# Inverting the first group's 32x32 systems in two 16x16 halves, with gate folding between the joins

## The diff under test

For group 0 alone, each 32x32 block is taken as two 16x16 blocks on its diagonal. GpSimd masks only these, VectorE inverts both halves together (`fold_halves`, `rows_of_halves`) and puts them into a cleared 32x32 block (`place_halves`). The corner below, which joins the two halves, is computed by TensorE in three sets of products: `crossing_products` and `row_products` of 128 each (32 units, four row blocks), with 16 columns, and `factor_products` of 64. ScalarE evicts the first with the scale minus one on the lower rows and zero on the upper; VectorE adds the others to what it has placed. The Gram blocks are kept in `own_grams` by one more copy on ScalarE. `warm_products` is gone; `fold` is cut in pieces of 1, 3, 1, 1 and 2 of the eight columns, which stand between the other products. The keys of group 1 are loaded ahead of the output weights, the masking of the scores goes ahead of the joins, the gate's columns are scaled on VectorE, and `solve(0, 0)` goes ahead of `solve(0, 1)`.

```diff
 PT = KP[:, :, S0:W3]
+HB = BL // 2
+halves = Tm[:, 480:480 + BL * HB]
+own_grams = St[:].rearrange("p s b a d -> p (s b a d)")[:, 0:NU * BL].rearrange("p (u j) -> p u j", j=BL)
+crossing = QG[:, 0:NU * BL].rearrange("p (u j) -> p u j", j=BL)
 w_out_t_sb = XE[:, 0:KD * FF].rearrange("p (c f) -> p c f", c=KD)
...
 blocks_at = PS[:, 0:2, :].rearrange("p k (u j) -> p (k u) j", j=BL)
+def halves_at(b):
+    return PS[:, b, :].rearrange("p (u k) -> p u k", k=HB)
...
         load_half(sp, QT, qt, 0, 0, ld_qt)
+        load_half(sp, KT[1], kt, 1, 0, ld_kt[1])
         sp.wait_ge(kk, 4)
         sp.dma_start(w_raw[:, :, 0:DM], w_out.rearrange("(k p) n -> p k n", p=P)).then_inc(ld_wo, 16)
-        load_half(sp, KT[1], kt, 1, 0, ld_kt[1])
         sp.dma_start(bet[1][:], beta[1]).then_inc(ld_bet[1], 16)
...
         pool.memset(zero[:], 0.0).then_inc(zero_ready, 1)
+        pool.memset(Tw[:, 0:BL * BL], 0.0).then_inc(t_clear, 1)
+        pool.memset(crossing[:, :, HB:BL], 0.0).then_inc(cross_clear, 1)
...
+        def strictly_lower_halves():
+            pool.wait_ge(e_as, 1)
+            for h in range(2):
+                of = slice(h * HB, (h + 1) * HB)
+                last = pool.affine_select(out=halves[:, h * HB * HB:(h + 1) * HB * HB].rearrange("p (i j) -> p i j", j=HB), in_=As[:, of, of], compare_op=ALU.is_gt, fill=0.0, base=0, pattern=[[1, HB], [-1, HB]], channel_multiplier=0)
+            last.then_inc(below, 1)
         def strictly_lower(g):
             pool.wait_ge(e_as, g + 1)
-            if g:
-                pool.wait_ge(td_ready, g)
-                pool.wait_ge(z_tt, g)
+            pool.wait_ge(td_ready, g)
+            pool.wait_ge(z_tt, g)
             pool.affine_select(out=Ts, in_=As[:], compare_op=ALU.is_gt, fill=0.0, base=0, pattern=[[1, BL], [-1, BL]], channel_multiplier=0).then_inc(below, 1)
-        strictly_lower(0)
+        strictly_lower_halves()
         pool.wait_ge(consts2, 4)
...
+        def keep_grams():
+            act.wait_ge(e_as, 1)
+            act.activation(own_grams, grams_at(0)[:, :, 0:BL], ACT.Copy).then_inc(e_gd, 1)
+        def crossing_part():
+            act.wait_ge(q_cross, 4)
+            act.wait_ge(lower_half, 1)
+            act.activation(crossing[:, :, 0:HB], halves_at(0), ACT.Copy, scale=low_half[:, P // BL:P // BL + 1]).then_inc(e_cross, 1)
         def lower_rows(g):
             act.wait_ge(td_ready, g + 1)
-            for c in range(1 if g < 2 else 2):
-                b = block(2 * c + 1)
-                last = act.activation(TT64[b, :, 1], TT64[b, :, 0], ACT.Copy)
+            if g == 0:
+                for c in range(2):
+                    b = block(2 * c + 1)
+                    last = act.activation(TT64[b, :, 1, 0:HB], TT64[b, :, 0, 0:HB], ACT.Copy)
+            else:
+                for c in range(1 if g < 2 else 2):
+                    b = block(2 * c + 1)
+                    last = act.activation(TT64[b, :, 1], TT64[b, :, 0], ACT.Copy)
             last.then_inc(e_tb, 1)
...
-        def fold():
+        def scale_w_out():
             last.then_inc(wscaled, 1)
-            act.wait_ge(wfold, 1)
-            for k in range(KF):
-                last = act.activation(w_raw[:, k, DM:RW], PS[:, 2, k * E:(k + 1) * E], ACT.Copy, scale=gl[:, k:k + 1])
-            last.then_inc(wfolded, 1)
+        def w_out_high():
             act.wait_ge(wscaled, 1)
+            act.activation(w_out_h[:, :, 0:DM], w_raw[:, :, 0:DM], ACT.Copy)
+        def w_gate_high():
             act.wait_ge(wfolded, 1)
-            act.activation(w_out_h[:], w_raw[:], ACT.Copy).then_inc(w_hi, 1)
+            act.activation(w_out_h[:, :, DM:RW], w_raw[:, :, DM:RW], ACT.Copy).then_inc(w_hi, 1)
...
         first_kt(act, 1)
         act.wait_ge(q_clear, 1)
         load_half(act, QT, qt, 0, 1, ld_qt)
+        load_half(act, KT[1], kt, 1, 1, ld_kt[1])
         odd_blocks(0)
         roots(0)
         cross_blocks(0)
+        keep_grams()
         take_scores(0)
-        load_half(act, KT[1], kt, 1, 1, ld_kt[1])
-        fold()
         odd_blocks(1)
+        scale_w_out()
+        crossing_part()
         lower_rows(0)
+        w_out_high()
         between(0)
         lower_block(0)
+        w_gate_high()
         roots(1)
         cross_blocks(1)
         for g in range(GROUPS):
...
+        def lower_of_halves():
+            rows = halves.rearrange("p (r j) -> p r j", j=HB)
+            dve.wait_ge(below, 1)
+            link(dve.scalar_tensor_tensor(rows, rows, -1.0, gamT[:, :].unsqueeze(2).to_broadcast([P, BL, HB]), ALU.mult, ALU.mult))
+        def fold_halves(l):
+            nb = HB // ST
+            rows = halves.rearrange("p (r b l) -> p r b l", b=nb, l=ST)
+            w = [P, HB, nb, l]
+            t = Tm[:, 0:BL * nb * l].rearrange("p (r b m) -> p r b m", b=nb, m=l)
+            for h in range(2):
+                r = slice(h * HB, (h + 1) * HB)
+                at = 480 + h * HB * HB
+                of = Tm[:, at:at + nb * ST * (HB + 1)].rearrange("p (b s) -> p b s", s=ST * (HB + 1))
+                last = dve.tensor_tensor(t[:, r], rows[:, r, :, l:l + 1].to_broadcast(w), of[:, :, l * HB:l * HB + l].unsqueeze(1).to_broadcast(w), ALU.mult)
+            link(last)
+            link(dve.tensor_tensor(rows[:, :, :, 0:l], rows[:, :, :, 0:l], t, ALU.add))
+        def rows_of_halves(b):
+            j = ST * b
+            n = HB - 1 - j
+            both = halves.rearrange("p (h i j) -> p h i j", h=2, j=HB)
+            w = [P, n, ST, j]
+            t = Tm[:, 0:2 * n * ST * j].rearrange("p (r l k) -> p r l k", l=ST, k=j)
+            for h in range(2):
+                last = dve.tensor_tensor(t[:, h * n:(h + 1) * n], both[:, h, j + 1:HB, j:j + ST].unsqueeze(3).to_broadcast(w), both[:, h, j:j + ST, 0:j].unsqueeze(1).to_broadcast(w), ALU.mult)
+            link(last)
+            link(dve.tensor_tensor(t[:, :, 0:2], t[:, :, 0:2], t[:, :, 2:4], ALU.add))
+            sums = Tm[:, 0:2 * n * ST * j].rearrange("p (h i l k) -> p h i l k", h=2, l=ST, k=j)
+            for l in range(2):
+                link(dve.tensor_tensor(both[:, :, j + 1:HB, 0:j], both[:, :, j + 1:HB, 0:j], sums[:, :, :, l], ALU.add))
+        def place_halves():
+            both = halves.rearrange("p (h i j) -> p h i j", h=2, j=HB)
+            to = Tw[:, :].rearrange("p (h s) -> p h s", h=2)[:, :, 0:HB * BL].rearrange("p h (i j) -> p h i j", j=BL)[:, :, :, 0:HB]
+            dve.wait_ge(t_clear, 1)
+            link(dve.tensor_tensor(to, both, gamT[:, :].rearrange("p (h j) -> p h j", h=2).unsqueeze(2).to_broadcast([P, 2, HB, HB]), ALU.mult))
+            link(dve.tensor_copy(Tw[:, 0:BL * BL:BL + 1], gamT[:, :]))
+            dve.transpose(T1u[:].rearrange("p u j -> p j u"), Ts.rearrange("p i j -> p j i")).then_inc(t_ready, 1)
+        def crossing_factor():
+            dve.wait_ge(q_factor, 2)
+            dve.tensor_tensor(T1u[:, :, 0:HB], T1u[:, :, 0:HB], halves_at(1), ALU.add).then_inc(d_factor, 1)
+        def crossing_rows():
+            dve.wait_ge(q_rows, 4)
+            for q in (3, 1):
+                last = dve.tensor_tensor(TT64[block(q), :, 1, HB:BL], TT64[block(q), :, 0, HB:BL], halves_at(3)[block(q)], ALU.add)
+            last.then_inc(d_tb, 1)
+            for q in (2, 0):
+                dve.tensor_tensor(TT64[block(q), :, 0, HB:BL], TT64[block(q), :, 0, HB:BL], halves_at(3)[block(q)], ALU.add)
+        def gates_of_w_out():
+            dve.wait_ge(wfold, 1)
+            dve.wait_ge(ld_wo, 32)
+            dve.tensor_tensor(w_raw[:, :, DM:RW], PS[:, 2, 0:KF * E].rearrange("p (k e) -> p k e", e=E), gl[:, :].unsqueeze(2).to_broadcast([P, KF, E]), ALU.mult).then_inc(wfolded, 1)
         def lower(g):
...
         scales(0)
-        lower(0)
+        lower_of_halves()
         for l in range(ST - 1, 0, -1):
-            fold_steps(l)
-        for b in range(1, BL // ST):
-            rows_of_t(b)
-            if b == 6:
-                dve.sem_inc(rows_near, 1)
-        place_factors(0)
+            fold_halves(l)
+        for b in range(1, HB // ST):
+            rows_of_halves(b)
+        place_halves()
         place_rows(0)
-        lower_rows(0)
+        mask_first()
+        crossing_factor()
         scale_v(0)
+        crossing_rows()
         systems(1)
         lower_block(0)
+        gates_of_w_out()
...
     def _(pe):
-        def warm_products(n):
-            for i in range(n):
-                pe.matmul(PS[:, 3, 0:P], ident[:], zero[:, 0:P], start=True, stop=True)
-        def fold():
+        def fold(a, b):
             pe.wait_ge(ld_wt, 32)
-            pe.wait_ge(e_as, 1)
+            pe.wait_ge(e_gd, 1)
             pe.wait_ge(e_gx, 1)
-            for k in range(KF):
+            for k in range(a, b):
                 for c in range(KD):
                     last = pe.matmul(PS[:, 2, k * E:(k + 1) * E], w_out_t_sb[:, c, k * P:(k + 1) * P], wg[:, c, :], start=(c == 0), stop=(c == KD - 1))
-            last.then_inc(wfold, 1)
+            if b == KF:
```

(58 more changed lines are left out.)

## What the kernel has to compute

```python
def _attn_ref(q, k, v, beta):
    k_n = k / (np.linalg.norm(k, axis=-1, keepdims=True) + 1e-06)
    state = np.zeros((B, H, D, D))
    for t in range(S):
        kt, vt, bt = k_n[:, :, t], v[:, :, t], beta[:, :, t, None]
        y[:, :, t] = np.einsum('bhd,bhde->bhe', q[:, :, t], state)
        v_old = np.einsum('bhde,bhd->bhe', state, kt)
        state = state + bt[:, :, :, None] * np.einsum('bhd,bhe->bhde', kt, vt - v_old)
    return y

def _moe_ref(x, w_in, w_out, g_ln):
    h = x @ w_in
    e = np.exp(h - np.max(h, axis=-1, keepdims=True))
    solu = h * e / (np.sum(e, axis=-1, keepdims=True) + 1e-09)
    mu, var = solu.mean(-1, keepdims=True), solu.var(-1, keepdims=True)
    return ((solu - mu) / np.sqrt(var + 1e-06) * g_ln) @ w_out      # 1536 tokens, 384 -> 1024 -> 384

# then: logits = x @ w_gate, top expert of 8 per token, relu(x @ w1[e]) @ w2[e], times the gate's weight
```

## Where the time went without the edit

| | before |
|---|---|
| median of 3 runs | 420.1 us |
| lowest to highest | 417.97 to 420.78 us |
| profiled execution, its time and span | 419.16 us, 417.4 us |
| mean granted TensorE clock | 0.988 |
| busy share of the span: TensorE, VectorE, ScalarE, GpSimd | 93%, 73%, 54%, 16% |
| chain that ended last: TensorE, VectorE | 77%, 15% |
| Gram products of group 1 (L1498): start, time | 27.88 us, 3.69 us |
| second join's products (L1536): start, time | 42.87 us, 2.46 us |
| w_gate and w_out_t landed, first product of the fold | 16.06 us |
| 15 to 40 us: TensorE, VectorE, ScalarE busy; DMA share | 20.31, 23.58, 11.88 us; 1.03 |

### Its profile

How to read it: one execution, slowest core, us unless ns; L and a number is a source line. 1 busy time by engine, 2 the same in 40 slices (tenths; PEclk the granted TensorE clock), 3 DMA queues, 4 the chain that set the end, 5 groups by cost and what they waited for, 6 DMA issues and landing times.

```text
span 417.4 us, 13171 instructions
## 1 busy us (share of the span) xinstructions
PE 387.2 (93%) x5501; PEld 368.3 (88%) x5502; DVE 304.7 (73%) x602; ACT 226.9 (54%) x409; POOL 66.2 (16%) x80
## 2 busy tenths in 40 slices
PE   3887998999999999999999989999999999999991
PEld 3787897889888889999878989999999999999991
DVE  5899898799986969944249877869487494628650
ACT  2546643778322366551147842858668584629550
POOL 3100300000200000010030004414245234110211
PEclk9999999999999999999999996999999999999998
DMA  6998003961000390100139411283755827180000
GB/s 159 315 217 226 4 5 81 211 243 38 22 24 6 76 204 24 41 22 24 41 97 397 170 40 42 63 307 115 268 196 195 320 79 293 42 316 4 27 2 27
DMA packets 25574, 52.00 MB, mean 125 GB/s; under 512 B 4468, under 2 KB 19120, under 8 KB 25040
## 3 DMA queue, kind: packets, MB, share of 16 engines
q1 hardware_dynamic: 21216, 44.95, 34.4%
q0 software_dynamic: 3136, 4.73, 3.7%
q10 hardware_dynamic: 1168, 1.52, 1.7%
HBM read 44.30 MB, written 9.44 MB: 129 GB/s over the span
## 4 chain that ended last, share of the span: by engine, by line
PE 77%; DVE 15%; issue 4%; ACT 2%; POOL 0%; DVEq 0%; POOLq 0%; ACTq 0%
PE PS L571 11%; PE PS L573 11%; PE PS L572 11%; PE PS L1697 8%; PE PS L1744 3%; PE PS L1754 3%; PE PS L1745 3%; PE PS L1603 3%; PE PS L1616 3%; PE PS L1551 2%; PE PS L1577 2%; PE PS L1591 2%; PE PS L1709 2%; PE PS L1563 2%; PE PS L548 2%
## 5 line engine op out<-in xcount | busy, mean ns | idle before, releaser
L571 PE MATMUL PS<-xTh,w1h 128*128 128x224 f32 (+3 forms) x198 | 55.7, 281 | 0.6 <-DVE hTl L480 0.6
L573 PE MATMUL PS<-xTh,w1l 128*128 128x224 f32 (+3 forms) x198 | 55.5, 280 | 0.0
L572 PE MATMUL PS<-xTl,w1h 128*128 128x224 f32 (+3 forms) x198 | 55.5, 280 | 0.0
L1697 PE MATMUL PS<-w_in_h,mlpT 128*128 128x512 f32 x144 | 46.2, 394 | 0.4 <-issue 0.4
L571 PE MATMUL PS<-w2h,hTh 128*128 128x384 f32 x136 | 46.1, 339 | 0.0
L573 PE MATMUL PS<-w2h,hTl 128*128 128x384 f32 x136 | 45.5, 335 | 0.0
L572 PE MATMUL PS<-w2l,hTh 128*128 128x384 f32 x136 | 45.4, 334 | 0.0
L480 DVE SCALAR_TENSOR_TENSOR hTl<-PS,hTh 128x384 fp32r<-128x384 f32 x64 | 35.4, 552 | 4.7 <-ACT hTh L378 4.7
L571 PEld LDWEIGHTS PS<-xTh,w1h 128*128 128x128 f32 x198 | 37.9, 191 | 1.0 <-DVE hTl L480 1.0
L506 POOL DMA_INDIRECT out<-yo,oiu x24 | 24.0, 1000 | 92.5 <-ACT yo L389 84.6
L573 PEld LDWEIGHTS PS<-xTh,w1l 128*128 128x128 f32 x198 | 37.9, 192 | 0.0
(11 more groups left out here) (194 smaller groups left out, 905.2 us busy)
## 6 DMA issues: line engine op xcount, KB each, us to landing
w1r<-w SPq DMA_DIRECT2D x8, 1536.0 KB, 6.5
w2r<-w SPq DMA_DIRECT2D x8, 1536.0 KB
KP<-kv SPq DMA_DIRECT2D x3, 1536.0 KB, 11.5
out<-zero SPq DMA_DIRECT2D x12, 192.0 KB, 3.9
x<-rowst SPq DMA_DIRECT2D x12, 192.0 KB, 1.9
QT<-qt SPq DMA_DIRECT2D x5, 384.0 KB, 6.2
yx<-yx SPq DMA_DIRECT2D x12, 144.0 KB
XE<-w_out_t SPq DMA_DIRECT2D x1, 1536.0 KB, 6.5
```

The lines of the kernel that those rows point to most:

```text
L571: pe.matmul(out_ap, lhs[0], rhs[0], start=first, stop=False)
L572: pe.matmul(out_ap, lhs[0], rhs[1], start=False, stop=False)
L573: return pe.matmul(out_ap, lhs[1], rhs[0], start=False, stop=final)
L1697: last = pe.matmul(PS[:, h_bank(g, n) + s, :], mlpT[:, n, x, c, :], w[:, c, o], start=(c == 0 and j == 0), stop=(c == KD - 1 and j == 2))
```

## Timing with the edit

Run time went up by 5.0%.

| | before | changed |
|---|---|---|
| median of 10 runs each | 420.44 us | 440.62 us |
| lowest to highest | 417.67 to 425.31 us | 437.81 to 445.02 us |
| ratio to before, 95% interval | | 1.0498 [1.0454, 1.0542] |
| profiled execution: its span | 417.4 us | 437.3 us |
| TensorE instructions (matmul, weight load) | 5501, 5502 | 6097, 6098 |

A forecast was written before the change was run, and what follows sets the result against it. VectorE bound the kernel before the first solve; after the change TensorE would, with ScalarE a second floor. A solve about 1.3 us earlier and up to 1 us from VectorE gave 418.2 us, range 415.2 to 421.0.

The forecast's parts named there:

- VectorE's gain of some 13.5 us: Before the first solve: halved inversion brings T1u near 25 us, some 13.5 us earlier, most of it not collected.
- TensorE becomes the bound: Before the first solve: with VectorE's chain cut, TensorE's fold, Gram products, joins and 640 new matmul instructions set the time.
- The 36 to 41 us that it gives as its sum: TensorE's sum before the first solve, with score wait and small gaps; the solve then starts between 43.5 and 47.5 us.
- VectorE's inversion in 9.5 us in place of 23.2: Inversion before T1u's transpose: half the elements and three steps in place of seven, but two instructions for each product.
- The fold's weights at about 16 us: Start of TensorE's work: the fold cannot begin before its weights land, about 16 us; the fold itself takes 10.41 us.
- New products at 8.5 to 17 ns a pair, 6.6 to 11 us: 640 new TensorE products before the solve: 11 us at the first join's 17 ns, 6.6 us if narrow ones cost half.
- The joins at 2.2 and 2.4 us: TensorE's two joins before the first solve, counted in its sum at 2.2 and 2.4 us.
- an unlikely case with 422.5 us in all: Strongest opposing case: loads delay fold and scaling 2 us, new products cost full 17 ns, idle TensorE loses clock; 422.5 us.
- ScalarE as a second floor near 46 us: Before the first solve: scaling ends at 30.5 us, then crossing eviction, factors, rows, two joins, three fold pieces: near 46 us.
- VectorE's freed time worth up to 1 us behind the solve: Beyond the earlier solve, up to 1 us gained from VectorE, which has the mask behind it.

## Looking back

### Why the prediction was wrong

The prediction was 418.2 us, 415.2 to 421.0; the kernel took 440.62 us. It said that VectorE's gain of some 13.5 us would mostly not be collected, because TensorE becomes the bound, and put TensorE's work from the landing of the fold's weights at 16 us to the first solve at a sum that ended between 43.5 and 47.5 us. The bound was right and the sum was wrong: the solve starts at 61.8 us. The 36 to 41 us that it gives as its sum do not follow from the terms that it names: 10.4, 3.7, 4.6 and 6.6 to 11 us are 25 to 30 us, which from 16 us end at 41 to 46 us, and some 2 us of waits make 43.5 to 47.5.

**Main cause.** The change gives TensorE 640 more pairs of weight load and matmul, 14 to 28 ns each when they run, in the one stretch where everything waits for TensorE. With these sets cut to one unit of 32 and all else kept, the first solve came 15.0 us earlier, the first MLP 14.5 us earlier, and the kernel took 425.33 us in place of 440.62 (without the corners of the other units its experts get somewhat other rows, so the two starts are the better numbers). They cost in two ways: about 11 us of execution, and 6.7 us in which TensorE stood still for its next instructions. Each gap ended 1.3 to 1.5 us after a 16 KB packet of the instruction queue, 128 pairs, had landed. One more gap of this kind, 3.2 us in the second group's Gram products, lies ahead of the new sets and stayed when they were cut. That it is the arrival of instructions, and not what these products wait for or what waits for them, was shown in the kernel before: 640 pairs of the shape of the two larger sets, put in place of 14 of its wide constant products, with no result that anything reads, ran 128 at a time in 1.90 us and then stopped, 22.9 us in all with 9.6 us of execution.

**Second cause.** The warm products (22 wide products of a constant that filled TensorE's waits) went with the change, and TensorE stayed at its lower clock level until 65.0 us, where the kernel before had risen at 38.7 us. The two joins took 3.6 us each in place of 2.2 and 2.5, the first solve 5.7 in place of 4.2. Taking the warm products out of the kernel before, and nothing else, gave the same slow joins and made it 2.1% slower [1.4%, 2.9%], 6 to 12 us; of this about 3 us stand at the first expert and are not shown to be the clock's. With the new sets cut to one unit and the warm products still gone, the first MLP began 3.4 us later than in the kernel before. How much of the 20 us the clock costs in the changed kernel itself was not separated: with 14 wide products put back into it the level fell again before the joins, and it took 441.52 us. The Trainium skill, "TensorE: Matmul & The Clock Gate", section "What's actually happening", says that "the default state is throttled, and activity releases the throttle"; the traces agree, with 213 and 112 ns for the same wide pair on either side of the rise.

Step by step:

- VectorE's inversion in 9.5 us in place of 23.2: right, 9.6 us measured, T1u 13.7 us earlier.
- The fold's weights at about 16 us: wrong, 18.9 us. The second group's keys now load ahead of them. That order is still the better one: with it undone the kernel took 445.7 us.
- New products at 8.5 to 17 ns a pair, 6.6 to 11 us: the execution took 11 us, but not as the prediction had it. It ran at 14 to 15 ns on four row blocks and 27.8 ns on two, at the lower level; half the columns brought nothing, since 16 columns on two row blocks took what 32 did. At the upper level's 9.5 and 17.3 ns the sets would take about 7 us, an estimate from the short stretch at that level with 14 wide products put back and from the first join in the kernel before. So that 11 us lies in the range is luck. The 17 ns came from that first join, which ran at the upper clock level with its instructions already there, after 28 slow pairs. The rate of a short set that follows slow work was taken for a rate that a long one can keep. This is the step that failed: a term for instructions that arrive, 9.9 us with the gap in the second group's Gram products, was missing.
- The joins at 2.2 and 2.4 us: 7.2 us together, for the lower level. The prediction had named the lost clock, but only as part of an unlikely case with 422.5 us in all. The clock row of the profile's page is no help there: it reads full speed from the start, since the trace has no record yet.
- ScalarE as a second floor near 46 us: with the new sets cut to one unit the solve started at 46.8 us, and the chain ran as the prediction had it, through ScalarE's scaling of the output weights (29.6 to 33.7 us) and the crossing part's eviction to 34.4 us, then through the joins and pieces of the fold. So this floor was right, and it leaves the change almost nothing even without the new sets; that the joins on it ran at the lower level was not foreseen. In the changed kernel TensorE's sum lies far above it.
- VectorE's freed time worth up to 1 us behind the solve: not seen. From the solve to the first MLP it takes 27.7 us in place of 24.7.

The terms add up: from 16.1 us the prediction had, at the upper end, some 30 us of work; 2.8 us of later weights, 9.9 us of gaps and 2.6 us on the joins bring its 46 to 61.

### What to carry to other kernels

Count instructions, not only their work: here TensorE got about 128 pairs of weight load and matmul every 3.7 us once it had run out, and one such stretch took 8.1 us while the loads filled the DMA engines, so a long set of pairs under 29 ns runs at the pace of its instructions. Short products next to long-running ones hide this, large sets of them do not, and moving work from an engine that is the bound pays only if the one that takes it can also fetch it. Before a "useless" wide product is replaced with useful narrow ones, ask what keeps the clock up, and look at the duration of one kind of product over time, since a clock row can show full speed merely because nothing was recorded yet.

### What the runs showed of the hardware that I had not expected

- TensorE ran out of instructions in a stretch without branches: with the DMA engines nearly idle, packets of 16 KB started 3.3 to 4.0 us apart, each in flight for about 0.9 to 1.4 us, and their instructions ran 1.3 to 1.6 us after landing; with the loads running, one stretch took 8.1 us.
- Bursts of 32x32 pairs with 16 columns on four row blocks in turn took 14.8 ns a pair at the lower clock level (1.90 us for 128) and 9.5 ns at the upper (1.59 us for 168), while 32x32 pairs with 32 columns on two row blocks took 28.3 ns (3.62 us for 128) and 17.3 ns (2.21 us). With 16 columns on two row blocks they took 27.8 ns at the lower level (3.47 us for 125), so there the row blocks made the difference and not the columns.
- The upper level, once reached by 14 wide products at 34.7 us, was lost again at 41.6 us, after narrow products with a gap of 2.21 us among them.
